# Chunk loads of the up phase issued by ScalarE at the end of its quad, in place of SyncE

### What is the reference?

```python
def attn(q, k, v):                      # (4, 8, 768, 64) each
    gamma = 1.0 - 2.0 ** (-5.0 - np.arange(8))
    state = zeros((4, 8, 64, 64))
    for t in range(768):
        state = gamma * state + k[:, :, t] outer v[:, :, t]
        y[:, :, t] = 64 ** -0.5 * q[:, :, t] @ state
    return y
x = attn(q, k, v) as (3072, 512)        # tokens x (heads, head_dim)
h = x @ w_in                            # 512 -> 2048
g = where(h >= 1, h, where(h <= -1, 0, (h + 1) ** 2 / 4))
x = g @ w_out                           # 2048 -> 512
a, b = x @ w1, x @ w2                   # 512 -> 1024 each
out = ((a * b) @ w3) @ w_out2           # 1024 -> 1024 -> 512
```

### Which lines change?

The loads of the chunks 1 to 5 of each of the batches 1, 2 and 3 are taken out of SyncE's list. ScalarE issues them instead: at the end of quad q (0 to 4) of batch b it waits until the scores of chunk q of batch b + 1 are done, issues the keys of chunk q + 1, and then, behind a wait for the attention of an earlier chunk, its values and its queries. The first chunk of each batch and the whole attention of batch 0 stay with SyncE.

```diff
--- before.py
+++ after.py
@@ -503,9 +503,6 @@
                     load_chunk(CPB)
                     for unit in range(4, 8):
                         load_unit(UP_UNIT + unit)
-                if more and q < CPB - 1 and (b == 0 or q != 1):
-                    load_v(chunk + 1)
-                    load_q(chunk + 1)
                 if b < BATCH - 2 and q == CPB:
                     load_chunk(CPB * (b + 2))
                 if more and q == QUADS - 1:
@@ -523,10 +520,6 @@
                         load_raw(B12, 0, range(3))
                     if b > 0 and q == 1:
                         store_g(C11, n - 1)
-                        if more:
-                            load_keys(chunk)
-                            load_v(chunk + 1)
-                            load_q(chunk + 1)
                         store_g(C22, n - 1)
                     if n > 0:
                         store_g(C12, n - 1)
@@ -545,8 +538,6 @@
 
                         load_unit(DOWN_UNIT + n - (LAST - 7))
                     store_g(C22, n)
-                if more and q < CPB - 1 and (b == 0 or q > 0):
-                    load_keys(chunk + 1)
                 if LAST - 5 <= n < LAST - 1:
 
                     place = n - (LAST - 5)
@@ -983,6 +974,14 @@
                                                 scale=chunk_decay[:, a:a + 1])
                 last.then_inc(state_decayed, 1)
 
+            def load_chunk(n):
+
+                act.wait_ge(scores_done, n)
+                act.dma_start(keys_1[:, :, :], chunks_d[n, :, 1:3, :]).then_inc(qk_loaded[n % 3], 16)
+                act.wait_ge(attn_done, n - 2)
+                act.dma_start(v_rows[:, n % 3, :], chunks_d[n, :, 3, :]).then_inc(v_loaded[n % 3], 16)
+                act.dma_start(q_cols[:, n % 3, :], chunks_d[n, :, 0, :]).then_inc(qk_loaded[n % 3], 16)
+
             def x_high(p, b):
                 if p in (1, 2, 3):
                     act.wait_ge(y_scaled, CPB * b + (CPB if p == 3 else CPB // 2))
@@ -1146,6 +1145,8 @@
                     snap(C11, n + 1)
                     relu(C11, n)
                     relu(C22, n)
+                    if b < BATCH - 1:
+                        load_chunk(CPB * (b + 1) + 1)
                     continue
                 if n == LAST:
 
@@ -1189,6 +1190,7 @@
                         snap(C11, n + 1)
                         relu(C22, n)
                         decay_state(CPB * (b + 1))
+                        load_chunk(CPB * (b + 1) + 2)
                     continue
                 if n > 0:
                     relu(C12, n - 1)
@@ -1209,6 +1211,8 @@
                 relu(C22, n)
                 if b < BATCH - 1 and 1 <= q < CPB:
                     decay_state(CPB * (b + 1) + q - 1)
+                if b < BATCH - 1 and q < CPB - 1:
+                    load_chunk(CPB * (b + 1) + q + 1)
                 if LAST - 5 <= n < LAST - 1:
                     unit_high(DOWN_UNIT + n - (LAST - 5))
                 if b < BATCH - 1 and q == QUADS - 2:
```

### What does the profiler show before the change?

The page is one execution under the profiler, slowest core; times in us unless marked ns, Lnnn a source line. Parts: engine busy times, 40 slices in busy tenths (PEclk is TensorE's granted clock), DMA queues, the critical chain, the costliest instruction groups (busy, mean ns, idle before and its releaser), DMA issues.

```text
span 939.9 us, 19506 instructions
## 1 busy us (share of the span) xinstructions
PE 925.0 (98%) x7858; PEld 900.6 (96%) x7858; DVE 679.0 (72%) x945; ACT 519.1 (55%) x855; POOL 131.7 (14%) x140
## 2 busy tenths in 40 slices
PE   8989999999999998999999999999999999999998
PEld 7879999999999997999999999999999999999998
DVE  5677797687577778979687698776455454788874
ACT  4648878778778878444344445434232243455443
POOL 1635201101000640000000022720000004100000
PEclk9999999999999999999999999999999999999999
DMA  9947545645633865172512624431311125355421
GB/s 326 330 158 227 183 145 175 214 150 163 211 118 109 271 204 185 64 266 92 200 69 95 229 94 153 180 109 60 102 68 60 58 75 173 131 180 191 151 101 68
DMA packets 78793, 144.17 MB, mean 153 GB/s; under 512 B 7536, under 2 KB 47472, under 8 KB 78704
## 3 DMA queue, kind: packets, MB, share of 16 engines
q1 hardware_dynamic: 76896, 140.58, 43.8%
q10 hardware_dynamic: 1808, 2.36, 0.7%
HBM read 90.48 MB, written 52.43 MB: 152 GB/s over the span
## 4 chain that ended last, share of the span: by engine, by line
PE 89%; DVE 4%; DMA 3%; ACT 2%; issue 2%; SPq 1%; POOL 1%; ACTq 0%; DVEq 0%
PE ps L750 47%; PE ps L828 33%; PE ps L738 4%; PE ps L678 2%; PE ps L685 1%; PE ps L646 1%; DVE x_parts L1508 1%; DMA g_scratch<-g_last 1%; PE ps L653 1%; DMA out_raw<-in_w_out 1%; DVE raw L1487 1%; DMA raw_regions<-in_w_dn 0%; ACT u_buf L1012 0%; DVE weights L1380 0%; DMA raw<-g_scratch 0%
## 5 line engine op out<-in xcount | busy, mean ns | idle before, releaser
L750 PE MATMUL ps<-x_parts,weights 128*128 128x384 f32 x2688 | 474.2, 335 | 0.7 <-ACT g_buf L1023 0.5
L750 PEld LDWEIGHTS ps<-x_parts,weights 128*128 128x128 f32 x2688 | 464.8, 188 | 4.6 <-ACT g_buf L1023 1.5
L828 PE MATMUL ps<-x_parts,weights 128*128 128x384 f32 x2016 | 352.2, 335 | 4.3 <-DVE x_parts L1508 2.8
L828 PEld LDWEIGHTS ps<-x_parts,weights 128*128 128x128 f32 x2016 | 349.1, 188 | 7.1 <-issue 5.0
L1036 ACT CAST x_parts<-raw 128x768 fp32r<-128x768 f32 x168 | 139.9, 837 | 159.0 <-PE ps L828 136.6
L1508 DVE TENSOR_TENSOR x_parts<-raw,x_parts 128x768 fp32r<-128x768 f32 x168 | 162.2, 968 | 60.5 <-ACT x_parts L1036 60.1
L1093 ACT COPY p_buf<-ps 128x384 f32<-128x384 f32 x96 | 46.1, 480 | 139.9 <-PE ps L750 139.9
L1570 DVE TENSOR_TENSOR p_buf<-ps,p_buf 128x384 f32<-128x384 f32 x96 | 53.2, 554 | 84.9 <-PE ps L750 84.9
L1487 DVE TENSOR_TENSOR raw<-raw 128x768 f32<-128x768 f32 x96 | 91.8, 958 | 1.2 <-DMA raw<-g_scratch 0.4
L1302 POOL TENSOR_TENSOR raw_regions<-raw_regions 128x256 f32<-128x256 f32 x25 | 21.9, 878 | 441.7 <-DMA raw_regions<-in_w_up 202.0
L1470 DVE SCALAR_TENSOR_TENSOR g_buf<-g_buf,u_buf 128x384 f32<-128x384 f32 x96 | 60.6, 638 | 25.2 <-ACT u_buf L1014 24.6
(11 more groups left out here) (84 smaller groups left out, 635.7 us busy)
## 6 DMA issues: line engine op xcount, KB each, us to landing
raw<-g_scratch SPq DMA_DIRECT2D x64, 384.0 KB, 5.0
g_scratch<-g_buf SPq DMA_DIRECT2D x96, 192.0 KB, 2.8
keys<-in_chunks SPq DMA_DIRECT2D x24, 512.0 KB, 4.7
p_scratch<-p_buf SPq DMA_DIRECT2D x64, 192.0 KB, 1.9
raw<-p_scratch SPq DMA_DIRECT2D x32, 384.0 KB, 4.9
raw_regions<-in_w_up SPq DMA_DIRECT2D x14, 512.0 KB, 4.5
v_rows<-in_chunks SPq DMA_DIRECT2D x24, 256.0 KB, 5.1
q_cols<-in_chunks SPq DMA_DIRECT2D x24, 256.0 KB, 5.4
```

Source lines behind the costliest of these rows:

```text
L750: last = nc.tensor.matmul(ps[:, bank, 0:TB], weights[:, region, op, w, kc * P:(kc + 1) * P], x_parts[:, slot, x, kc * TB:(kc + 1) * TB], s ...
L828: last = nc.tensor.matmul(ps[:, lo + mp, 0:TB], weights[:, region, op, w, mp * P:(mp + 1) * P], x_parts[:, slot, x, jj * TB:(jj + 1) * TB] ...
```

### How long did it take before?

| | |
|---|---|
| time, median of 3 (lowest, highest) | 940.75 us (939.87, 941.85) |
| the profiled execution: its own time, its span | 941.78 us, 939.9 us |
| TensorE busy, in the whole span | 925.0 us (98%) |
| VectorE | 679.0 us (72%) |
| ScalarE | 519.1 us (55%) |
| GpSimd | 131.7 us (14%) |
| granted TensorE clock | 1.00 |
| keys, values, queries: issues on SyncE | 24 each; 512, 256 and 256 KB |
| median time from issue to landing | 4.7, 5.1 and 5.4 us |

### Did it help?

About level: a run takes 0.42% more time than it did.

The kernel after the change takes 944.87 us (median of 7 runs, 943.3 to 947.75). The kernel before, run beside it, takes 941.85 us (939.46 to 943.13). The ratio is 1.0042, with a 95% interval of 1.0026 to 1.0057: slower, by 3 to 4 us.

The account below looks back on a forecast made before the run. TensorE was taken to bound the up phase, with ScalarE's issues mostly filling idle time. With 0.1 us of stall, and perhaps some tenths where delays add, it predicted 941.0 us, range 939.4 to 943.6.

Parts of the forecast that it names:

- no measurable change as the likeliest case: Whole kernel: time within 0.2% of before, chance 0.70; faster by over 0.2% had 0.05, slower by over 0.2% 0.25.
- the transfers themselves leave at about the same time in the quad as before, and land before the next scores: Chunk loads moved to ScalarE: claimed to leave about when they did before and land before the next scores.
- the sum: The forecast's total for the up phase: 0.1 us of stall, perhaps some tenths more where two delays add.
- The issue time on ScalarE: End of 15 quads: three issues of 1.1 to 1.3 us in all, 17 to 20 us together on ScalarE.
- the slip from it: First quad of batches 1 and 2: everything on ScalarE behind the 0.26 us idle moves by 0.85 to 1.03 us.
- a slack of 0.97: Same quad: the copy ended at 227.35 us, TensorE's product 3 that needs it starts at 228.32, leaving 0.97 us.
- the stall there: First quad of batches 1 and 2: TensorE waits 0 to 0.06 us for ScalarE's copy, twice.
- The way to the other side that it named: Half of the 15 quads: long issues or waits for scores hold ScalarE 0.6 us beyond slack in each of eight; 945.5 us.
- The bound on the gain: Up phase, 125 to 290 us: TensorE is busy 163.84 of 165.00 us, so at most 1.2 us can be won.

### Why was the prediction wrong?

**What was forecast.** 941.0 us with a range of 939.4 to 943.6, and no measurable change as the likeliest case. Measured were 944.87 us and a ratio of 1.0042 (1.0026 to 1.0057). The kernel is slower, and the time lies above the range.

**The main cause of the measured outcome.** In the first quad of batches 1 and 2 the change issues keys, values and queries of the second chunk of the next batch as one group of 1 MB, 6.5 us or less before TensorE wants its scores. The queries, last of the group, landed 6.2 us after their issue. The values were late as well: in the second of these quads they were scaled until 232.59 us and the queries landed at 232.42, and the scores, which need both, began at 232.68. TensorE stood still for 0.8 us in each of the two quads, which grew by 1.10 and 1.08 us, together 2.18 us of a loss of 3.70 us in the up phase. Before, the values had left 8.7 us and the queries 8.2 us ahead of the keys (217.04, 217.52 and 225.73 us). With the values of just these two chunks put back to SyncE, the up phase of the profile went from 249.99 to 247.87 us and the ratio from 1.0042 to 1.0015. The opposite test agrees: in the kernel before the change, with the loads of these two chunks made late on SyncE and none moved to ScalarE, the kernel took 943.42 us for 940.46, ratio 1.0032, and TensorE waited 2.6 us for the queries (1.6 us with the change, where they were less late). The sharpest test kept 42 of the 45 issues on ScalarE, with the values a quad early. In the order keys, values, queries it was at 1.0035 of before, with two waits of 1.1 us for queries that landed in 6.6 us. In the order keys, queries, values it was at 1.0008, without these waits, the queries landing in 4.7 and 4.9 us. So most of the time is lost by when the transfers leave, and in which order; that ScalarE issues them is the smaller part.

**The step that failed: "the transfers themselves leave at about the same time in the quad as before, and land before the next scores".** It holds for the keys, which left even 1.4 us earlier in their stretch. It fails for values and queries, which the kernel before issued at the head of the quad. The timeline of the kernel before had both lines: values at 217.0 us and keys at 225.7 us. I read the second as the time of the whole chunk, where the values and queries issued beside it, at 226.2 and 226.7 us, belonged to the next chunk. Nor did the sum set the landing time against the moment of the scores: keys left at 225.73 and landed 4.8 us later at 230.5, and the scores began at 230.56. That left less than 0.1 us for anything behind them. The Trainium skill, in "DMA: Bandwidth & Descriptors", section "Issuing engines are not separate DMA queues", states that transfers issued by different engines run on the same 16 DMA engines and interleave, so that another issuer only saves issue time; the traces agree in that no landing got shorter by much: over all chunk loads the median is 5.1 us after the change and 5.2 us before.

**A second effect that the prediction did not have.** Later values are also scaled later on GpSimd. For the sixth chunk of batch 1 the scaling now ran beside VectorE's gates. It took 1.74 us in place of 1.04, and the two gates took 1.87 us in place of 1.02, one of them 1.40 us alone. TensorE's scores, which wait for the gate after them, stood 0.73 us, and that stretch grew by 0.85 us. With that chunk's values put back too, gates and scaling had their old durations and this wait was gone. The kernel was then at 1.0002 of before (0.999 to 1.0013). The Trainium skill, in "SBUF — State Buffer", section "Who interferes with whom", states that a VectorE instruction with two inputs in SBUF contends with a GpSimd instruction that reads SBUF. Both gates read two tiles of SBUF and the scaling reads two as well; the trace agrees with its 1.87 and 1.74 us. No run here tells this mechanism from another that lets the two slow each other.

**The issue time on ScalarE: its price was right, the slip from it was put too high.** Three issues were forecast at 1.1 to 1.3 us; their medians add to 1.27 us. The copies in the tightest quad were forecast to slip by 0.85 to 1.03 us against a slack of 0.97. From the first matmul of the seven products the first copy slipped from 2.44 us to 2.83 us, so by 0.39 us, and TensorE did not wait for it. One reason stands in the timeline: the issue of the keys (225.38 us, 0.33 us long) ran beside an activation of ScalarE (225.37 us, 0.62 us long), so only the other two stood between that activation and the copy. That the stall there was nearly nothing was thus right, with slack to spare that the sum did not see. With 30 issues of keys and queries on ScalarE and all values back on SyncE the ratio was 0.9992.

**The way to the other side that it named: only a small part.** It had ScalarE stand still for up to 2 us in eight quads, and 945.5 us. The time came near that, by another mechanism. Single issues did take up to 1.88 us with the change. The one at 244.31 us cost TensorE about 0.3 us: its quad took 9.82 us (244.07 to 253.89), and 9.51 us before (243.06 to 252.57). With 45 small transfers of 0.50, 0.62 and 0.63 us on ScalarE in place of the change, 1.74 us a quad, the kernel did lose 0.34%, a part of it by keys that landed later. With 42 chunk loads on ScalarE in the good order it lost 0.08%, with an interval that holds zero. How much ScalarE can take between the two was not measured.

**The bound on the gain: right.** At most 1.2 us could be won in the stretch that was read, and the best kernel of all runs is 0.08% below before, which is not distinguishable from no change.

**The whole account, and what stays open.** The parts read in the trace are 1.10 + 1.08 us for the two late groups, 0.85 us for the slowed gates, 0.31 us for the long issue and 0.36 us of small delays, together 3.70 us. The up phase of the profile grew by only 2.58 us, because one quad of the kernel before held a stall of 1.12 us that no other profile has (10.65 us for 9.53, with 0.89 us in which TensorE waited for nothing that the profile shows). Without it the two agree: 3.70 us, and some 4 us by the ratio of the timed runs. What that stall was, no run told. Each kernel was profiled once, so parts of a few tenths are the less certain ones; the two waits before the scores are shown by runs in both directions.

### What carries over to other kernels?

When a load moves to another engine's list, list for each single transfer when it left, when it landed and when its data were first wanted, under the number of the tile it fills and not of the quad it is issued in. In a group of loads, issue what the next step waits for first and what can wait last: here the swap of two lines was worth 2.5 us. Before blaming the engine that issues, make the load late on the old engine; and where a dummy load stands for a real one, check that its issue takes as long.

### What did the runs show of the hardware?

- Time to landing depends on the place in a group issued back to back. In the two tight quads of the runs with ScalarE issuing, the keys (512 KB, first) landed in 4.3 to 4.9 us, the 256 KB transfer issued second in 4.7 to 6.0 us, and the third in 5.7 to 6.6 us, whichever tile it filled. Over all 15 groups of the change the third took 3.9 to 6.2 us: longer than the second in the ten groups where the issue of the second was short, and 3.9 to 5.3 us in the five where that issue itself took 1.06 to 1.47 us.
- An issue on ScalarE took 0.33 us for the keys and 0.45 to 0.47 us as median for values and queries of half the size. With HBM as source and target, and 64 bytes a row, it took 0.50 to 0.63 us. Single issues took up to 2.17 us.
- GpSimd's scaling and VectorE's gates, side by side, lost 0.70 and 0.85 us (1.74 for 1.04 us, 1.87 for 1.02 us).
- An issue on ScalarE ran beside its own activation: the issue at 225.38 us, the activation from 225.37 to 225.99 us.
